# A chunked recurrence run on pairs of batches, with half of the next layer's columns computed between its links

**Trace summary.** One profiled execution on the slowest core, in us unless ns is written; L12 is line 12 of the kernel. 1 busy time (PEld: TensorE's weight loads), 2 busy tenths in 40 slices (PEclk: granted clock), 3 DMA queues, 4 the chain that ended last, 5 costly groups with the idle time before them and its releaser, 6 DMA issues.

```text
span 1819.4 us, 31159 instructions
## 1 busy us (share of the span) xinstructions
PE 1721.1 (95%) x13008; PEld 1575.6 (87%) x13008; DVE 660.3 (36%) x1049; ACT 601.5 (33%) x1215; POOL 389.3 (21%) x533
## 2 busy tenths in 40 slices
PE   5659899899999989999999999999999999999999
PEld 5659898898988979798899887899999999999998
DVE  6601724427244212522322233433333333333333
ACT  4423443534335324533533353312212121212111
POOL 4473042070420603212321240101011010101000
PEclk8767869779698767999999999999999999999999
DMA  6531413414143040200000011000101010101001
GB/s 112 92 64 40 85 37 78 83 41 88 35 85 66 19 117 2 88 15 15 15 1 15 1 32 34 1 20 14 32 1 33 1 32 1 33 1 32 1 30 58
DMA packets 241210, 70.48 MB, mean 39 GB/s; under 512 B 220336, under 2 KB 235696, under 8 KB 240688
## 3 DMA queue, kind: packets, MB, share of 16 engines
q1 hardware_dynamic: 238864, 60.64, 16.0%
q0 software_dynamic: 2208, 7.87, 1.3%
HBM read 52.74 MB, written 15.73 MB: 38 GB/s over the span
## 4 chain that ended last, share of the span: by engine, by line
PE 86%; SPq 2%; DMA 2%; issue 1%; ACT 1%; DVE 1%; DVEq 0%; ACTq 0%; POOLq 0%
PE bank L622 9%; PE bank L624 9%; PE bank L623 9%; PE bank L518 4%; PE bank L610 4%; PE bank L611 4%; PE bank L613 4%; PE bank L614 4%; PE bank L612 4%; PE bank L616 4%; PE bank L615 4%; PE bank L617 4%; PE bank L529 4%; PE bank L544 3%; PE bank L515 3%; PE bank L575 2%
## 5 line engine op out<-in xcount | busy, mean ns | idle before, releaser
L1084 ACT ACTIVATE HH<-bank 128x512 fp32r<-128x512 f32 x192 | 114.8, 598 | 533.2 <-PE bank L617 533.1
L622 PE MATMUL bank<-U_hi,HH 128*128 128x320 f32 x768 | 237.3, 309 | 0.0
L624 PE MATMUL bank<-U_lo,HH 128*128 128x320 f32 x768 | 236.9, 309 | 0.0
L623 PE MATMUL bank<-U_hi,HL 128*128 128x320 f32 x768 | 236.7, 308 | 0.0
L863 DVE SCALAR_TENSOR_TENSOR HL<-bank,HH 128x512 fp32r<-128x512 f32 x192 | 132.6, 691 | 248.5 <-ACT HH L1084 248.4
L878 DVE SCALAR_TENSOR_TENSOR X<-bank,P,X 128x320 f32<-128x320 f32 x168 | 92.5, 551 | 171.4 <-PE bank L624 171.4
L1188 POOL TENSOR_TENSOR GL<-RG,GH 128x512 fp32r<-128x512 f32 x72 | 94.2, 1312 | 261.9 <-DVE RG L826 228.5
L622 PEld LDWEIGHTS bank<-U_hi,HH 128*128 128x128 f32 x768 | 144.0, 187 | 2.2 <-issue 0.5
L623 PEld LDWEIGHTS bank<-U_hi,HL 128*128 128x128 f32 x768 | 144.0, 188 | 1.6
L624 PEld LDWEIGHTS bank<-U_lo,HH 128*128 128x128 f32 x768 | 144.0, 188 | 0.0
L826 DVE SCALAR_TENSOR_TENSOR RG<-bank,RG 128x512 f32<-128x512 f32 x96 | 66.0, 690 | 213.9 <-ACT RG L1038 212.5
(11 more groups left out here) (167 smaller groups left out, 3688.8 us busy)
## 6 DMA issues: line engine op xcount, KB each, us to landing
RAW<-in_moe_w SPq DMA_DIRECT2D x8, 640.0 KB, 6.0
RAW<-in_moe_w SPq DMA_DIRECT2D x16, 256.0 KB, 3.1
W<-in_w SPq DMA_DIRECT2D x24, 160.0 KB, 3.1
AR<-in_a SPq DMA_DIRECT2D x48, 80.0 KB, 2.7
AR<-in_r SPq DMA_DIRECT2D x48, 80.0 KB, 2.9
KB<-in_k SPq DMA_DIRECT2D x48, 80.0 KB, 2.8
KB<-in_b SPq DMA_DIRECT2D x48, 80.0 KB, 2.9
VU<-in_v SPq DMA_DIRECT2D x48, 80.0 KB, 3.0
```

The source lines that it names most:

```text
L622: e.matmul(bank.tile[:, 0:DM], gh[:, f, cols], who[:, f, :], start=f == 0, stop=False)
L623: e.matmul(bank.tile[:, 0:DM], gl[:, f, cols], who[:, f, :], start=False, stop=False)
L624: return e.matmul(bank.tile[:, 0:DM], gh[:, f, cols], wlo[:, f, :], start=False, stop=f == n_f - 1)
L1084: e.activation(HH[step % 2][:, f, :], bank.tile[:, :], ACT.Relu).then_inc(hh_done, 1)
```

**Old kernel.**

| | before |
|---|---|
| time, median of 3 runs | 1817.33 us (1813.08 to 1825.1) |
| the profiled execution's own time | 1821.13 us |
| its span | 1819.4 us |
| PE busy | 1721.1 us (95%) |
| PEld busy | 1575.6 us (87%) |
| DVE busy | 660.3 us (36%) |
| ACT busy | 601.5 us (33%) |
| POOL busy | 389.3 us (21%) |
| mean granted PE clock | 0.915 |
| chain that ended last | PE 86% |

**Reference program.**

```python
for t in range(S):                       # 4 x 8 states of 40 x 40
    y[:, :, t] = einsum('bhd,bhde->bhe', rt, state)
    Sa = einsum('bhde,bhe->bhd', state, at)
    state = state * wt[:, :, None, :] - einsum('bhd,bhe->bhde', Sa, bt) + einsum('bhd,bhe->bhde', vt, kt)
x = y.transpose(0, 2, 1, 3).reshape(3072, 320)
x = square(maximum(x @ w_in, 0)) @ w_out            # w_in 320 x 2048
for e in range(4):                                  # w1[e] 320 x 1024
    out += p[:, e:e + 1] * (maximum(x @ w1[e], 0) @ w2[e])
```

**Change tried.** The unit of the recurrence becomes a group: one span of two batches, 12 groups instead of 6 spans, first the six spans of batches 0 and 1, then those of 2 and 3. Two groups are prepared before the first link. Group g + 2 is prepared in eight pieces that stand between the ten stages of group g's two links, and the corners of g + 1's inverses in the last two gaps. The operands lose their padding (80 columns for a pair of heads instead of 104). The inversion runs once for each group on 64 lanes. The reciprocals are written twice by one instruction, where ScalarE made the second copy.

The y tiles are transposed from SBUF (turn_y) into a block of x. The first layer is cut in two halves of 1,024 columns of w_in, and from group 2 on four up steps and four down steps stand in the gaps of each group: 40 of the 96 steps. The other 56, one block of the first half and six of the second, run after the recurrence. The down product has the weights as stationary operand and 512 rows as moving one, so that its result is transposed and feeds the second layer without a transpose; the sums of the first half go through DRAM (part_dram), as does x. The PSUM banks are divided: four for the recurrence, one for up and three for down steps while it runs.

```diff
+def prepare_slots(n):
+    a, b = n, n + 1
+    return [
+        [("scale", a)],
+        [("turn_ar", a), ("load_ar", a + 1), ("products", b), ("load_w", b + 1), ("reciprocals", b)],
+        [("turn_kb", a)],
+        [("scores", a)],
+        [("scale", b)],
+        [("turn_ar", b), ("load_ar", b + 1), ("products", b + 1), ("load_w", b + 2), ("reciprocals", b + 1)],
+        [("turn_kb", b)],
+        [("scores", b), ("invert", n // 2)],
+    ]
...
+def feed_forward(n_blocks, NF):
+    seq = [(0, j) for j in range(n_blocks - 1)] + [(1, 0), (0, n_blocks - 1)] + [(1, j) for j in range(1, n_blocks)]
+    return [(half, j, f) for half, j in seq for f in range(NF)]
...
+    for g in range(NG):
+        slots = [keep(s) for s in prepare_slots(2 * g + 4)] if g + 2 < NG else [[]] * 8
+        gaps = slots + (corners(g + 1) if g + 1 < NG else [[], []])
...
         for c in range(2):
+            for stage in ("right_sides", "solve", "update", "attend", "output"):
+                for n in (2 * g, 2 * g + 1):
+                    yield stage, n, c
+                if stage == "solve":
+                    for n in (2 * g, 2 * g + 1):
+                        yield "spread_r", n, c
+                if stage == "output" and not (c and g % NS == NS - 1):
+                    for n in (2 * g, 2 * g + 1):
+                        yield "turn_state", n, c
+                if at == 0 and g:
+                    yield "turn_y", 2 * g - 2
+                    yield "turn_y", 2 * g - 1
+                    if g % 2 == 0:
+                        yield "spill", g // 2 - 1
...
+                if at in (2, 4, 6, 8) and g >= 2:
+                    yield "post", *steps[k - 1]
+                if at == 7 and g + 1 < NG:
+                    yield "bring_back", g + 1
+                yield from gaps[at]
+                if at % 2 and pieces:
+                    yield pieces.pop(0)
+                if g >= 2 and at in (1, 3, 5, 7):
+                    yield "up", *steps[k]
+                    k += 1
+                if g >= 2 and at in (2, 4, 6, 8) and k >= 2:
+                    yield "down", *steps[k - 2]
+                at += 1
...
+    while k < len(steps):
...
+        yield "up", *steps[k]
+        yield "post", *steps[k]
+        yield "down", *steps[k - 1]
...
+        RINGS = {"a": (4, 5, 6, 7), "up": (0,), "down": (1, 2, 3), "up_later": (0, 4, 5), "up_c": (0, 4, 5, 6), "down_c": (1, 2, 3, 7)}
...
-                e.reciprocal(CI[m][:, :, 0, :], CT[m][:, :, :, 1:C + 1].rearrange("p q c t -> p (q c) t")).then_inc(inverted, 1)
+                e.reciprocal(CI[:, :, :, :, :].rearrange("p q c x t -> p (q c) x t"),
+                             CT[m][:, :, :, 1:C + 1].rearrange("p q c t -> p (q c) t").unsqueeze(2)
+                             .broadcast_to([PW, 2 * NP, 2, C])).then_inc(inverted, 1)
...
-                e.matmul(bank.tile[:, 0:DM], gh[:, f, cols], who[:, f, :], start=f == 0, stop=False)
-                e.matmul(bank.tile[:, 0:DM], gl[:, f, cols], who[:, f, :], start=False, stop=False)
-                return e.matmul(bank.tile[:, 0:DM], gh[:, f, cols], wlo[:, f, :], start=False, stop=f == n_f - 1)
+                for bank, cols in ((d0, slice(0, 128)), (d1, slice(128, 256))):
+                    if start:
+                        free(e, bank)
+                    e.matmul(bank.tile[:, :], whi[:, f, cols], gh[:, :], start=start, stop=False)
+                    e.matmul(bank.tile[:, :], whi[:, f, cols], gl[:, :], start=False, stop=False)
+                    t = e.matmul(bank.tile[:, :], wlo[:, f, cols], gh[:, :], start=False, stop=stop)
...
+                e.matmul(d2.tile[:, :], wtail[:, f, :], gh[:, :], start=start, stop=False)
+                t = e.matmul(d2.tile[:, :], wtail[:, f, :], gl[:, :], start=False, stop=stop)
...
+            def post(half, j, f):
...
+                e.scalar_tensor_tensor(out=RL[m][:, :], in0=bank.tile[:, :], scalar=0.0, in1=RL[m][:, :],
+                                       op0=ALU.max, op1=ALU.mult).then_inc(bank.emptied, 1)
+                wait_emptied(e, bank)
+                e.tensor_tensor(GL[m][:, :], RL[m][:, :], GH[m][:, :].bitcast(F32), ALU.subtract).then_inc(gl_done, 1)
```

More of the change, by code:

```diff
@@ L15 @@
 Turn = namedtuple("Turn", "tile filled emptied nth")
[L18 to L75, removed]
-        for c in range(2):
[L77 to L130, removed]
@@ new lines, in corners, with order, keep @@
+def corners(g):
+    return [[("corner_first", 2 * g), ("corner_first", 2 * g + 1)],
+            [("corner_last", 2 * g), ("corner_last", 2 * g + 1)]]
+def feed_forward(n_blocks, NF):
+    seq = [(0, j) for j in range(n_blocks - 1)] + [(1, 0), (0, n_blocks - 1)] + [(1, j) for j in range(1, n_blocks)]
+    return [(half, j, f) for half, j in seq for f in range(NF)]
+def order(NG, NS, NF, NU, n_units):
+    n_blocks = NG // 2
+    steps = feed_forward(n_blocks, NF)
+    beside = (n_blocks - 1) * NF
+    def keep(slot):
+        return [s for s in slot if not (s[0] in ("load_ar", "products", "load_w", "reciprocals") and s[1] >= 2 * NG)]
+    yield "load_w", 0
+    yield "load_kb", 0
+    yield "load_ar", 0
+    yield "products", 0
+    yield "load_w", 1
+    yield "reciprocals", 0
+    yield "load_kb", 1
+    for i, slot in enumerate(prepare_slots(0)):
+        yield from slot
+        if i == 1:
+            yield "load_kb", 2
+        if i == 5:
+            yield "load_kb", 3
+    for n in range(4):
+        yield "load_v", n
+    yield "load_half", 0
+    for n in (4, 5):
+        yield "load_kb", n
+    for i, slot in enumerate(prepare_slots(2)):
+        yield from slot
+        if i == 3:
+            yield "bring_back", 0
+    for slot in corners(0):
+        yield from slot
+    k = 0
+    for g in range(NG):
+        slots = [keep(s) for s in prepare_slots(2 * g + 4)] if g + 2 < NG else [[]] * 8
+        gaps = slots + (corners(g + 1) if g + 1 < NG else [[], []])
+        if g < 2:
+            pieces = [[("split_in", 0, 0), ("split_in", 0, 1), ("split_in", 0, 2)],
+                      [("split_out", 0, 0), ("split_out", 0, 1)]][g]
+        elif g + 1 == NG:
+            pieces = [("split_in", 1, 0), ("split_in", 1, 1), ("split_in", 1, 2), ("split_out", 1, 0), ("split_out", 1, 1)]
+        else:
+            pieces = []
+        at = 0
+        for c in range(2):
+            for stage in ("right_sides", "solve", "update", "attend", "output"):
[12 more added lines that the diff above has]
+                        yield "spill", g // 2 - 1
+                    if g + 1 == NG:
+                        yield "prepared",
+                        yield "load_half", 1
+                        yield "load_x", 0
+                if at in (2, 4, 6, 8) and g >= 2:
[11 more added lines that the diff above has]
+                at += 1
+        for n in (2 * g + 6, 2 * g + 7):
+            if n < 2 * NG:
+                yield "load_kb", n
+        for n in (2 * g + 4, 2 * g + 5):
+            if n < 2 * NG:
+                yield "load_v", n
+    yield "turn_y", 2 * NG - 2
+    yield "turn_y", 2 * NG - 1
+    yield "spill", n_blocks - 1
+    yield "ended",
+    yield "load_part", 0
+    yield "load_x", 1
+    yield "load_probs",
+    while k < len(steps):
+        half, j, f = steps[k]
+        if f == 0 and half and j:
+            if j + 1 < n_blocks:
+                yield "load_x", j + 1
+            yield "load_part", j
+        yield "up", *steps[k]
+        yield "post", *steps[k]
+        yield "down", *steps[k - 1]
+        if steps[k - 1][0:2] == (0, n_blocks - 1) and steps[k - 1][2] == NF - 1:
+            yield "load_unit", 0
+            yield "probs",
+        k += 1
@@ L163, in order_of_c @@
     before = None
     for u in range(n_units):
-        for blk in range(NS):
+        for blk in range(n_blocks):
             for f in range(NU):
                 yield "up_c", u, blk, f
-            if u == 0 and blk + 2 < NS:
-                for bb in range(NB):
-                    yield "turn_x2", blk + 2, bb
+                if u == 0 and blk == 0 and f == 0:
+                    yield "down", *steps[k - 1]
             if before:
-                for tt in range(NB):
+                for tt in range(4):
@@ L201, in build @@
     N_UNITS = 2 * NE
-    SETS = 2 * NB
-    ORDER = [*order_of_a(NS, NB), *order_of_b(NS, NB, NFB, N_YL), *order_of_c(NS, NB, NU, N_UNITS)]
-    with ExitStack() as ctx, ExitStack() as sa, ExitStack() as sb_:
+    SETS = 6
+    ORDER = list(order(NG, NS, NF, NU, N_UNITS))
+    UP_AT = {step[1:]: i for i, step in enumerate(s for s in ORDER if s[0] == "up")}
+    BLOCK_AT = {step[1:3]: i for i, step in enumerate(s for s in ORDER if s[0] == "down" and s[3] == NF - 1)}
+    with ExitStack() as ctx:
         def sb(scope, name, shape, dtype=F32):
@@ L217, in build, with take @@
         emptied = [semaphore(f"emptied{i}") for i in range(8)]
-        turns, at = {}, 0
-        for step in ORDER:
[L220 to L224, removed]
```

(171 more changed lines are left out.)

1296 lines of the change are left out of this document (529 added, 767 removed).

**Estimate beforehand.** The prediction took TensorE to set the time from end to end: recurrence 100 + 583 + 145 = 828 us plus 895 us behind it gave 1,723 us; it predicted 1,725 us, 1,670 to 1,780 in 8 of 10 cases.

**After the run.** New time over old: 1.0402, so slower.

The kernel takes 1890.98 us (median of 4 runs, 1889.91 to 1897.34) where the one before takes 1819.17 us in the same runs: ratio 1.0402, 95% interval 1.0359 to 1.0445. It is 4% slower. The profiled execution's span is 1888.2 us, against 1819.4 us.

What follows compares the result with a forecast made beforehand.

Steps and rivals of the forecast that it cites:

- as nearly cancelling: In the recurrence, gains from narrower operands and clock were taken to offset losses from hand-overs and the reciprocal, leaving 828 us.
- the hold of 6.7 us: In a link's middle, the reciprocal writes 1,024 elements instead of 512 and holds VectorE about 6.7 us, 20 times.
- two batches cover less than four: In the recurrence, two batches cover a link's hand-overs less well than four; a loss given no separate size.
- a higher clock from the 512-column products: In the recurrence, 512-column products fill TensorE and raise its clock, winning back some time; no separate size given.
- the forecast 828: Preparation and recurrence together: 100 + 583 + 145 = 828 us, instead of 746 before the change.
- 100 + 583: Before the first link 100 us instead of 165; then the chain's own 543 us of TensorE work and some 40 of preparation.
- The 145 us for the moved steps: Between the links, the chain takes in 40 first-layer steps, adding 145 us to the recurrence.
- 56 times 3.6 us: First layer behind the chain: 56 of 96 steps at 3.6 us each, 203 us; the layer's 370 us become about 205.
- the first link at 100 us: Start of the chain: it begins after two pairs are prepared, estimated at 100 us instead of 165.
- the price of a step after transposing: First layer: a transposed step is 16 products of 512 columns, 3.6 us, the same as before, so transposing saves nothing by itself.
- the second layer's 690 us: Second feed-forward layer: loses its transposes of x2 and takes about 690 us instead of 703.
- the way in which it could end slower: Recurrence: hand-overs and VectorE bind links, 76 us a two-link group instead of about 61, kernel 1,905 us; slower by over 1%: 0.04.

**Why the prediction was wrong.**

The prediction was 1,725 us (1,670 to 1,780) and faster; the kernel takes 1891 us and is 4% slower. Of the 165 us by which the profiled execution is over the sum of 1,723 us, 112 lie in the recurrence (940 instead of 828), 47 in the first layer behind it (252 instead of 205) and 6 in the second layer (696 instead of 690).

**The main cause of the slowdown** is the recurrence on pairs of batches with a long VectorE instruction in the middle of each pair's link. Before the change recurrence and preparation took 746 us; with it they take 940 us, and the 194 us more outweigh the 118 and 7 us that the layers behind give back. The reciprocal, 6.55 us instead of 3.35, stands in front of the state update; the update frees one of only four PSUM banks; TensorE waits, up to 7.8 us at a time, and its granted clock is lower than without this hold (0.80 against 0.84 between the links). With most of the reciprocals left out, and nothing else changed, the recurrence ended at 842 instead of 938 us and the kernel took 1791.5 us (ratio 0.988 to the one before): 99 us less, where the whole slowdown is 72. With the reciprocal only computed once it took 1836.8 us. In a version without the first-layer steps between the links, eight banks instead of four ended the recurrence at 889 instead of 962 us (one execution each).

**The step that failed** is the one that took gains and losses in the recurrence "as nearly cancelling". The prediction saw the hold of 6.7 us and that two batches cover less than four, and gave neither a size. The hold was 96 us: 13 before the first link, 39 of idle time between the links (TensorE's waits on the state update were 46 us with it and 3 without) and 44 in which the same products took longer. The prediction named the wait as a loss; a loss by the clock it did not name. It expected a higher clock from the 512-column products. The clock is indeed 0.61 without the moved steps and 0.80 with them, but that is only the level that the kernel before had between 133 and 746 us (0.80) with no such product in it. The small products of the recurrence were priced from rows at 0.81, and in groups without steps they ran at 0.61.

That 842 us with nearly no reciprocals lie only 14 us from the forecast 828 is luck. Without hold and without steps, preparation and recurrence took 792 us (one execution), more than the 740 of the kernel before, where the forecast had 100 + 583 = 683, about 109 too little; the links ran at a clock of 0.73 and with 65 us of idle time. The steps then added 51 us where it had 145, 94 too much. The two errors nearly cancel.

**The 145 us for the moved steps** were a cost that did not occur. A version without these 40 steps between the links took 1914.2 us (one execution), and its recurrence ended 24 us later than with them. Without the hold, the steps lengthen the recurrence by 51 us. Either way they cost far less than their products: in part they fill TensorE's idle time (30 to 41 us of it), in part the clock is higher with them. So moving steps between the links was a good part of the change; it paid back some of what a slow recurrence had lost.

**The stage behind the recurrence**, which took 47 us more than forecast, was priced at 56 times 3.6 us, and inside a block the steps take 3.63 us. Left out were the hand-overs at the ends of blocks: five waits of about 3.7 us for VectorE's sums, one of 14.2 us for the conversion of weights whose load had just been issued, 34 us of idle time in all, and products at the lower clock behind them (the stage's clock is 0.93). With the down step two steps behind its up step, the kernel took 1867.6 us and the stage 219 us; with the conversion moved as well, and the reciprocal computed once, the stage took 206 us at a clock of 1.00, the forecast number.

**What was right:** the first link at 100 us (measured 100.0), the price of a step after transposing (16 products of 0.23 us, as much as the old 20), the second layer's 690 us (696), and the way in which it could end slower: a pair's link bound by its hand-overs and by VectorE, with a group of 76 us and 1,905 us for the kernel; a group of 71.7 us and 1891 us were measured. It was given 4 chances in 100, although the prediction itself counted 20 holds of up to 6.7 us inside a link, 134 us in all.

The change can be made to pay: with the reciprocal computed once and in two pieces a gap apart (ScalarE makes the second copy), the down step two steps behind its up step, and the conversion later than its load, it is faster than the kernel before. Two measurements of this version gave 1773.6 and 1775.4 us, ratio 0.979 and 0.978 to the kernel before.

**What to carry to other kernels.**

When independent work becomes thinner (two batches instead of four, four PSUM banks instead of eight), look for the longest single instruction of each helper engine that stands in order before something the critical chain needs; shorten it, cut it or place it elsewhere before anything else. Here 6.55 us, 24 times, were worth 96 us. Do not judge a stretch of TensorE by its busy share alone; read the granted clock beside it. Half of what the hold cost between the links was idle time, the other half showed only in the clock, and 29 us of added products cost 1 us, because they filled idle time and the clock was higher with them. Do not let an engine that executes in order wait for data whose load was issued just before: what stands behind it waits too (here 9.68 us of ScalarE, 14.2 us of TensorE).

**What the runs showed of the hardware.**

In the version without the first-layer steps between the links TensorE stayed at 1.2 GHz through 27 us of small fp32 products without a gap (265 records, busy 27.00 of 27 us) behind a wait of 2.16 us. In two groups of links, 29 us of added fp32 products (128x128 by 128 columns) went with a mean clock of 0.77 instead of 0.62 and with 5 us of idle time instead of 17, and the 145 us grew by 1 us.

The fp32 reciprocal on VectorE takes 0.55 us for 64 elements a partition, 1.74 for 256, 3.35 for 512 and 6.55 for 1,024, about 6.4 ns an element, where a multiplication by a mask out of PSUM (L778 before the change) takes 0.69 us for 512. The Trainium skill, VectorE: DVE Perf Modes, section "First, the fixed hardware budget", has it as an iterative divide with a repeat count of 8. The trace agrees in that an element costs 4.9 times as much as in the multiplication; it does not show the count.

VectorE's subtraction of two SBUF tensors into GL takes 0.69 us, in 81 of 81 cases without a GpSimd instruction beside it. Three times it began inside a GpSimd subtraction of 2.35 to 2.87 us: from 905.8, 934.9 and 1024.2 us on it took 0.94, 2.40 and 3.38 us, and each time it ended 0.55 us after GpSimd's. That agrees with the Trainium skill, SBUF — State Buffer, section "SBUF: two separate sides", by which the two engines share a port pair as an exclusive lock. No run was made to test it.
